# Attention and routed experts in fp32: the bonus on the diagonal of the score tile, logits from feature-major y

**Profile.** How to read it: one execution, slowest core, us unless ns; L and a number is a source line. 1 busy time by engine, 2 the same in 40 slices (tenths; PEclk the granted TensorE clock), 3 DMA queues, 4 the chain that set the end, 5 groups by cost and what they waited for, 6 DMA issues and landing times.

```text
span 778.1 us, 14875 instructions
## 1 busy us (share of the span) xinstructions
PE 696.8 (90%) x4629; PEld 617.4 (79%) x4630; DVE 290.8 (37%) x543; ACT 245.7 (32%) x550; POOL 227.1 (29%) x253
## 2 busy tenths in 40 slices
PE   2979898802899999999999949999999999999998
PEld 2779788701799999989999937898898888988987
DVE  7787888487522222342222212211202212122020
ACT  1545655531422222342222223313213123132121
POOL 9836666262211111101111035312303113033020
PEclk9889999955899999999999978999999999999999
DMA  7997997123511111151111111100110011010101
GB/s 199 287 270 216 273 272 255 52 81 100 196 41 41 41 48 42 50 162 40 43 48 41 42 52 40 31 31 31 31 41 21 26 40 30 36 30 21 41 1 40
DMA packets 32520, 65.84 MB, mean 85 GB/s; under 512 B 7600, under 2 KB 22064, under 8 KB 32480
## 3 DMA queue, kind: packets, MB, share of 16 engines
q1 hardware_dynamic: 21632, 44.29, 19.1%
q0 software_dynamic: 3648, 11.21, 5.1%
q10 hardware_dynamic: 7200, 9.83, 3.6%
HBM read 49.20 MB, written 16.12 MB: 84 GB/s over the span
## 4 chain that ended last, share of the span: by engine, by line
PE 73%; DVE 4%; issue 3%; DMA 2%; POOL 1%; ACT 1%; ACTq 0%; DVEq 0%; POOLq 0%
PE ps L1236 64%; PE ps L1262 3%; PE ps L1227 1%; DMA xg<-x_rows,idx_now 1%; PE ps L1288 1%; PE ps L1150 1%; PE ps L1145 1%; PE ps L1180 1%; PE ps L1121 1%; DVE totp L936 1%; DVE ob L983 0%; PE ps L1160 0%; DMA yg<-y_rows,idx_now 0%; POOL yg L563 0%; POOL h2l L580 0%
## 5 line engine op out<-in xcount | busy, mean ns | idle before, releaser
L1236 PE MATMUL ps<-yTh,minw_hi 128*128 128x512 f32 x324 | 129.0, 398 | 1.2 <-DVE yTl L1072 1.2
L1236 PE MATMUL ps<-yTh,minw_lo 128*128 128x512 f32 x324 | 127.2, 393 | 0.0
L1236 PE MATMUL ps<-yTl,minw_hi 128*128 128x512 f32 x324 | 127.1, 392 | 0.0
L580 POOL TENSOR_TENSOR h2l<-max,h2h 128x512 fp32r<-128x512 f32 x36 | 46.5, 1291 | 203.1 <-ACT h2h L735 203.1
L1079 DVE TENSOR_TENSOR max<-ps,max 128x512 f32<-128x512 f32 x36 | 24.9, 692 | 180.8 <-PE ps L1236 180.8
L1236 PEld LDWEIGHTS ps<-yTh,minw_hi 128*128 128x128 f32 x324 | 61.4, 190 | 13.6 <-DVE yTl L1072 1.6
L1236 PEld LDWEIGHTS ps<-yTh,minw_lo 128*128 128x128 f32 x324 | 61.3, 189 | 13.0
L1236 PEld LDWEIGHTS ps<-yTl,minw_hi 128*128 128x128 f32 x324 | 61.5, 190 | 12.2
L1236 PE MATMUL ps<-w1h,xTh 128*128 (+1 forms) x162 | 67.6, 417 | 3.5 <-ACT xTh L652 2.4
L1236 PE MATMUL ps<-w2h,hTh 128*128 x208 | 69.9, 336 | 0.8 <-DVE hTl L1053 0.8
L1236 PE MATMUL ps<-w2h,hTl 128*128 x208 | 69.9, 336 | 0.0
(11 more groups left out here) (184 smaller groups left out, 1255.6 us busy)
## 6 DMA issues: line engine op xcount, KB each, us to landing
rkv_sb<-in_rkv SPq DMA_DIRECT2D x24, 576.0 KB, 7.7
rkT<-in_rk_turned SPq DMA_DIRECT2D x48, 192.0 KB, 5.8
y_rows<-y_sb ACTq DMA_DIRECT2D x26, 192.0 KB, 1.9
x_rows<-y_sb ACTq DMA_DIRECT2D x24, 192.0 KB, 4.9
stage<-in_w SPq DMA_DIRECT2D x9, 512.0 KB, 4.5
out<-o_sb SPq DMA_DIRECT2D x24, 192.0 KB, 1.9
stage<-in_m_in SPq DMA_DIRECT2D x9, 384.0 KB, 5.4
stage<-in_w SPq DMA_DIRECT2D x6, 576.0 KB, 4.0
```

Source lines behind the costliest of these rows:

```text
L580: pool.tensor_tensor(h2l[:, f, :], max2[:, f % 2, :], h2h[:, f, :].bitcast(F32), ALU.subtract).then_inc(h2lo, 1)
L1236: last = pe.matmul(out_ap, a(k), b(k), start=(k == 0 and n == 0), stop=(k == chunks - 1 and n == 2))
```

**Old kernel.**

| what | value |
| --- | --- |
| time, median of 3 runs | 781.39 us (779.4 to 782.21) |
| time of the profiled execution | 781.32 us |
| its span | 778.1 us, mean granted TensorE clock 0.947 |
| TensorE busy over the span | 696.8 us (90%) |
| VectorE, ScalarE, GpSimd busy over the span | 290.8, 245.7, 227.1 us |
| scores of tile 3 start, scores of tile 20 start | 26.63 us, 124.20 us |
| 60 to 80 us: PE, DVE, ACT, POOL busy | 19.61, 16.43, 11.96, 11.19 us |
| scaling of r and k by VectorE (L807), 22 of them from 20 to 170 us | 29.6 us busy, 1348 ns each |
| last attention product ends, last logits taken from (L852) | 147.5 us, 157.15 us |

**Reference program.**

```python
def _attn_ref(r, k, v, w, u):          # B, H, S, D = 4, 8, 768, 48
    for t in range(S):
        kt, vt, rt = (k[:, :, t], v[:, :, t], r[:, :, t])
        cur = np.einsum('bhd,bhe->bhde', u[None] * kt, vt)
        y[:, :, t] = np.einsum('bhd,bhde->bhe', rt, state + cur)
        state = w[None, :, :, None] * state + np.einsum('bhd,bhe->bhde', kt, vt)

def _moe_ref(x, ...):                  # x = y of 3072 tokens x 384; 8 experts, 384 -> 1024 -> 384
    logits = x @ w_gate + modality_bias[modality_id]
    e_idx = np.argmax(logits, axis=1)  # one expert a token
    ...
    out[mask] = gate_w[mask, None] * (np.maximum(x[mask] @ w1[e], 0.0) @ w2[e])

def _moe2_ref(x, w1, w2, w3, w_out):   # 384 -> 768 -> 384
    return np.maximum(np.maximum(x @ w1, x @ w2), x @ w3) @ w_out
```

**Patch.**

- The bonus goes to the diagonal of the score tile. ScalarE writes the identity times the bonus of the head into `aT` (eight pieces of 128 x 128 for a tile), two tiles ahead; VectorE then copies the scores above the diagonal over it, and the product with v holds the bonus. `aT` gets a third buffer, `vb` goes, and x is a plain copy.
- The logits come from yT, which is there before x: four products with 8 output rows each, in four column groups of 32, one for each pair of heads; a copy; and one product with a stack of identities (`fold`) that adds the four parts. The turning of x and its copy go, and logits come one tile earlier.
- Odd pairs of heads hold their two heads in the other order in `state`, `rkT` and `wcol`, so that the state products of two neighbouring pairs lie on four different 64 x 64 tiles of TensorE. yT takes two banks of PSUM.
- GpSimd makes the products for the bonus two tiles ahead, and in front of the keys for the state.

```diff
-        aT = take_xh("aT", [P, 2, 2, NPAIR * P], 2 * DM)
+        aT = take("aT", [P, 3, 2, NPAIR * P])
...
-        PS, PYT, PYK, PKV, PX, PL = 0, 2, 3, 5, 6, 7
+        PS, PYT, PYK, PKV, PP, PL = 0, 2, 4, 5, 6, 7
         PR, PK, PA = 0, 1, 2
         ROWS = DP + D
+        PART = 32
+        PROWS = PART * (NPAIR - 1) + E
+
+        def head(a, rows):
+            return 2 * a + (rows ^ (a & 1))
+
+        def home(n, a):
+            return n ^ (a & 1)
...
+            def bonus_products(b, c, i):
+
                 pool.wait_ge(rkv_in[c], (b + 1) * 16)
-                if c < CB - 1:
-                    wait_from_first(pool, kv_done, b * (CB - 1) + (0, -1, 1, 2, 3)[c])
-                    pool.tensor_tensor(k_s[:, c % 2, :], kv, kdecay.rearrange("p h d -> p (h d)"),
-                                       ALU.mult).then_inc(ks_ready, 1)
                 wait_from_first(pool, rku_ready, i)
-                pool.tensor_tensor(rk, rkv_sb[:, c, 0:DM], kv, ALU.mult).then_inc(rk_made, 1)
+                pool.tensor_tensor(rk, rkv_sb[:, c, 0:DM], rkv_sb[:, c, DM:2 * DM], ALU.mult).then_inc(rk_made, 1)
                 pool.wait_ge(rk_made, i + 1)
                 wait_from_first(pool, bonus_ready, i - 1)
                 pool.tensor_tensor(rku[:, c % 2].rearrange("p h d -> p (h d)"), rk, u_sb,
                                    ALU.mult).then_inc(rku_ready, 1)
 
-            token_products(0, 0, 0)
+            def state_keys(b, c):
+                if c < CB - 1:
+                    wait_from_first(pool, kv_done, b * (CB - 1) + (0, -1, 1, 2, 3)[c])
+                    pool.tensor_tensor(k_s[:, c % 2, :], rkv_sb[:, c, DM:2 * DM], kdecay.rearrange("p h d -> p (h d)"),
+                                       ALU.mult).then_inc(ks_ready, 1)
+
+            bonus_products(0, 0, 0)
+            bonus_products(0, 1, 1)
+            pool.wait_ge(decay_ready, 1)
+            state_keys(0, 0)
 
             def tile(b, c, i):
-                if not (isinstance(i, int) and i + 1 >= NT):
-                    token_products(b + (c + 1) // CB, (c + 1) % CB, i + 1)
+                static = isinstance(i, int)
+                if not (static and i + 2 >= NT):
+                    bonus_products(b + (c + 2) // CB, (c + 2) % CB, i + 2)
+                if not (static and i + 1 >= NT):
+                    state_keys(b + (c + 1) // CB, (c + 1) % CB)
...
-            def v_bonus(i, c):
+            turned_decay = ps[:, PS, :].rearrange("p (q o n s) -> p q o n s", q=2, o=2, n=2)[:, :, :, :, 0:D]
+            decay_rows = kdecay.rearrange("p (q o n) d -> p q o n d", q=2, o=2)
+            act.activation(decay_rows[:, :, 0], turned_decay[:, :, 0], ACT.Copy)
+            for n in range(2):
+                last = act.activation(decay_rows[:, :, 1, n], turned_decay[:, :, 1, 1 - n], ACT.Copy)
+            last.then_inc(decay_ready, 1)
+
+            def bonus_diagonal(i, c):
                 act.wait_ge(bonus_ready, i + 1)
-                wait_from_first(act, x_ready, i - 1)
-                for h in range(H):
-                    last = act.activation(vb[:, c % 2, h, :], rkv_sb[:, c, 2 * DM + h * D:2 * DM + (h + 1) * D],
-                                          ACT.Copy, scale=bonus[:, c % 2, h:h + 1])
-                last.then_inc(vb_ready, 1)
+                wait_from_first(act, yT_done, i - 2)
+                for n in range(2):
+                    for a in range(NPAIR):
+                        h = head(a, n)
+                        last = act.activation(aT[:, c % 3, n, a * P:(a + 1) * P], ident[:, :],
+                                              ACT.Copy, scale=bonus[:, c % 2, h:h + 1])
+                last.then_inc(diag_ready, 1)
 
             def copy_yT(i, c):
                 act.wait_ge(yT_done, i + 1)
                 wait_from_first(act, y_done, i - 1)
-                act.activation(yT[0:ROWS, c % 2].rearrange("p a t -> p (a t)"), ps[0:ROWS, PYT, :],
+                wait_from_first(act, part_done, i - 1)
+                act.activation(yT[0:ROWS, c % 2].rearrange("p (q o) t -> p o q t", o=2),
+                               ps[0:ROWS, PYT:PYT + 2, 0:2 * P].rearrange("p o (q t) -> p o q t", q=2),
                                ACT.Copy).then_inc(yT_copied, 1)
 
             def store_x(i, c):
                 act.wait_ge(x_ready, i + 1)
                 act.dma_start(x_dram[bass.ds(i * P, P), :], x_sb[:, c % 2, :]).then_inc(x_stored[c % 2], 16)
 
-            def copy_xT(i, c):
-                act.wait_ge(xt_done, i + 1)
+            def copy_part(i, c):
+                act.wait_ge(part_done, i + 1)
                 wait_from_first(act, l_done, i - 1)
-                act.activation(xT[:, c % 2].rearrange("p c t -> p (c t)"), ps[:, PX, 0:DM], ACT.Copy).then_inc(xT_copied, 1)
+                act.activation(lpart[0:PROWS, c % 2], ps[0:PROWS, PP, 0:P], ACT.Copy).then_inc(part_copied, 1)
+
+            act.wait_ge(pool_const, 1)
+            bonus_diagonal(0, 0)
+            bonus_diagonal(1, 1)
 
             def tile(b, c, i):
                 static = isinstance(i, int)
-                v_bonus(i, c)
+                if not (static and i + 2 >= NT):
+                    bonus_diagonal(i + 2, c + 2)
                 copy_yT(i, c)
                 if not (static and i < 1):
                     store_x(i - 1, c - 1)
-                if not (static and i < 2):
-                    copy_xT(i - 2, c)
+                    copy_part(i - 1, c - 1)
...
             def sum_bonus(i, c):
                 dve.wait_ge(rku_ready, i + 1)
-                wait_from_first(dve, vb_ready, i - 1)
+                wait_from_first(dve, diag_ready, i - 1)
                 dve.tensor_reduce(bonus[:, c % 2, :], rku[:, c % 2], AX_X, ALU.add).then_inc(bonus_ready, 1)
 
             def mask(i, c):
 
-                wait_from_first(dve, yT_done, i - 1)
+                dve.wait_ge(diag_ready, i + 1)
                 for n in range(2):
                     dve.wait_ge(a_done, i + 1)
                     dve.nop(nofuse=True)
-                    dve.copy_predicated(aT[:, c % 2, n, :],
+                    dve.copy_predicated(aT[:, c % 3, n, :],
                                         later[:, :, :].rearrange("p h t -> p (h t)").bitcast(I32),
                                         ps[:, PS + n, :]).then_inc(masked, 1)
 
...
 
             def make_x(b, c, i):
                 dve.wait_ge(y_done, i + 1)
-                dve.wait_ge(vb_ready, i + 1)
-                wait_from_first(dve, xt_done, i - 1)
                 wait_from_first(dve, x_stored[c % 2], (b * (CB // 2) + c // 2) * 16)
-                dve.tensor_tensor(x_sb[:, c % 2, :].rearrange("p (h d) -> p h d", h=H),
-                                  ps[:, PYK, :].rearrange("p (h d) -> p h d", h=H)[:, :, 0:D],
-                                  vb[:, c % 2], ALU.add).then_inc(x_ready, 1)
+                dve.tensor_copy(x_sb[:, c % 2, :].rearrange("p (h d) -> p h d", h=H),
+                                ps[:, PYK, :].rearrange("p (h d) -> p h d", h=H)[:, :, 0:D]).then_inc(x_ready, 1)
 
             def take_logits(i):
                 dve.wait_ge(l_done, i + 1)
...
                                   tok_bias[:, bass.ds(i, 1), :].rearrange("p a e -> p (a e)"), ALU.add).then_inc(lg_ready, 1)
 
             scale_rkT(0, 0, 0)
+            sum_bonus(0, 0)
             scale_rkT(0, 1, 1)
+            sum_bonus(1, 1)
             dve.wait_ge(pool_const, 1)
-            dve.wait_ge(aT_zeroed, 1)
             mask(0, 0)
-            sum_bonus(0, 0)
 
             def tile(b, c, i):
                 static = isinstance(i, int)
@@ -869,12 +896,12 @@
                     update_state(b, c, i)
                 if not (static and i < 1):
                     make_x(b, c - 1, i - 1)
-                if not (static and i + 1 >= NT):
-                    sum_bonus(i + 1, c + 1)
-                if static and i == 3:
+                if not (static and i + 2 >= NT):
+                    sum_bonus(i + 2, c + 2)
+                if static and i == 2:
                     dve.wait_ge(pool_const, 2)
-                if not (static and i < 3):
-                    take_logits(i - 3)
+                if not (static and i < 2):
+                    take_logits(i - 2)
...
+                        h = head(a, n)
                         last = pe.matmul(ps[rows(n), PKV, a * D:(a + 1) * D], k_s[:, c % 2, h * D:(h + 1) * D],
                                          rkv_sb[:, c, 2 * DM + h * D:2 * DM + (h + 1) * D], start=True, stop=True)
                 last.then_inc(kv_done, 1)
...
                 if c > 0:
                     for a in range(NPAIR):
                         for n in range(2):
-                            pe.matmul(ps[rows(n), PYT, a * P:(a + 1) * P], state[rows(n), c % 2, a, :],
-                                      rkT[rows(n), c, 0, a, :], start=(a == 0), stop=False, skip_group_check=True)
+                            at = rows(home(n, a))
```

(107 more changed lines are left out.)

**Outcome.** The edit cost 8.5% of the run time.

The changed kernel takes 847.35 us (median of 4 runs, 846.47 to 847.9) against 780.39 us of the kernel before in the same series (778.16 to 782.21): ratio 1.0848, 95% interval 1.0812 to 1.0885. It is slower by 67 us. The 67 us arise ahead of the routing: in the profiled executions the last logits are taken by 224.94 us instead of 157.32.

A forecast was written before the change was run, and what follows sets the result against it. The attention stage was taken to set the end, paced by a ring through the engines' program order: start 24.5, 12 x 7.6 + 9 x 10.1 = 182, last tiles 10, 59 us more, 840; lowered to 838 us, range 812 to 860.

The forecast's parts named there:

- The round, found in the programs' order: Attention stage: ScalarE's diagonal of tile i+2 awaits VectorE's late bonus sum; yT copy and TensorE's next attend follow; 59 us more.
- The length of a plain tile, 7.6 us: Attention tile without weight split: 7.0 us with handoffs, about 8.6 at TensorE's lower clock; 7.6 taken, 12 times.
- A tile with a weight split, 10.1 us: Nine attention tiles where VectorE also waits for the weight split behind the diagonal: durations added to 10.1 us each.
- The two ends: Attention stage's start until about 24.5 us and last tiles 10 us, around the repeated tiles; logits at 217 instead of 157.
- The shorter end of the stage, put at 7 us: End of the attention stage: some 7 us cut, since logits no longer wait for x, its turn and its copy.
- The 2 us taken off the sum for a clock held up: Whole kernel: sum of 840 us lowered slightly to 838 us for clock held up.
- TensorE's saving, put at 0.85 us a tile: TensorE in attention: three transposes and three small products go, five small products come, state product maybe four abreast; 0.85 us saved.
- The way to the other side, 762 us: Attention stage: ring hides under existing waits, shorter TensorE work and stage end count, 24 x 0.5 + 7; faster 0.10.

**Why the prediction was right, and where its terms were off.**

**The main cause.** The changed kernel is 67 us slower (847.35 against 780.39 us) because the order of its engines' programs makes a closed round of one tile: VectorE sums the bonus of tile i+2 behind the state update of tile i and the x of tile i-1; ScalarE makes the diagonal of tile i+2 from it, and only then copies yT of tile i; TensorE's next attend waits for that copy; the next state update waits for attend. 21 rounds of 8.65 us replace tiles of 5.74, and all of the 67 us lie ahead of the last logits (224.94 against 157.32 us). This is shown from both sides. With the same work in another order (yT copy and weight split ahead of the diagonal, bonus sum ahead of the state update) the kernel took 768.89 us, 1.7% faster than before (ratio 0.9832, 0.9775 to 0.9889). And with only the order put into the kernel before, none of the change's new work, that kernel took 844.35 us (ratio 1.0805, 1.077 to 1.0839).

**The round, found in the programs' order.** The prediction followed each engine's `tile` line by line and asked what the first instruction of ScalarE's tile waits for. That held: ScalarE was idle for 120.8 us ahead of the diagonal, all for the bonus sum, and TensorE for 43.6 us ahead of the state products, all for the yT copy. The Trainium skill (PSUM — Partial Sum Buffer, Engine vs sequencer instructions) says that the queues of ScalarE, VectorE and GpSimd are strictly first in, first out; the trace agrees: in each of the 22 tiles that make a diagonal the yT copy stood behind its eight pieces, though its input was long there (one copy began at 100.33 us, and the products it copies had ended at 95.18).

**The length of a plain tile, 7.6 us.** Measured 8.5. The prediction had 7.0 at full clock and 8.6 at the lower one, and took a mean. The lower end was right: 7.00 us is what the round takes in a tile at full clock, seen when the scores were computed twice. The weight between them was wrong: with TensorE waiting some 2.3 us ahead of each attend, its granted clock was 0.64 from 30 to 220 us, and in 19 of the 21 rounds the products with v took 1.95 us (1.2 GHz) and not 1.08. This term was 12 x 0.9 = 11 us too small.

**A tile with a weight split, 10.1 us.** Measured 8.8. The prediction added durations one behind the other. In the trace of the changed kernel the split begins 2.98 us after the diagonal does and not 3.75.

```profile
89.02 0.69 ACT L633 ACTIVATE aT<-ident,bonus 128x128 f32<-128x128 f32 x2 [5.51 <-DVE bonus L843]
...
92.00 0.83 ACT L670 ACTIVATE minw_hi<-stage 128x768 f32 x1
```

ScalarE's next instruction begins before the last one ends, and the store's issue ran beside the diagonal; VectorE's rows overlap by about 0.1 us each in the same way. This term was 9 x 1.3 = 12 us too large, so the errors in the two terms cancel: 182 us were forecast for the 21 rounds, and 181.6 measured. That the sum was this close is luck.

**The two ends.** The prediction had the first round at 24.5 us; it began at 28.9. VectorE's program sums the bonus of tile 1, whose load GpSimd got only at 19.41 us, ahead of the mask of tile 0, and that mask now also needs tile 0's diagonal. With the sum of tile 1 put behind the mask, in a kernel without the round, the first attend began at 22.45 us instead of 25.10 (19.75 in the kernel before); the rest was not tested. The prediction had 10 us from the last round to the last logits; the trace has 14.5. The shorter end of the stage, put at 7 us, gave 4.8: from the last attend to the last logits 4.96 us instead of 9.78, because ScalarE's copy of the partial logits stands behind the store, which waits for x. Together these make the logits come at 225 us and not 217, and the kernel 847 us and not 840. The 2 us taken off the sum for a clock held up went the wrong way.

**TensorE's saving, put at 0.85 us a tile.** The size was right: at full clock the state products, turns of x and logit products took 1.08 + 0.49 + 0.73 us a tile before, and state products, logit parts and their sum 0.65 + 0.41 + 0.39 after. The four products abreast do what they should: 304 instructions took 13.3 us instead of 22.2. The Trainium skill (TensorEngine Tiling (Array Packing), Key Properties) has tiles of the array working in parallel, and here the trace agrees. But these four abreast showed no gain in the end: with them undone in the kernel whose order has no round the ratio to before was 0.9845 instead of 0.9832, inside either interval, and alone in the kernel before they took 784.77 us against 780.58 (ratio 1.0057, 1.0033 to 1.008).

**The way to the other side, 762 us.** The prediction named a round that hides under waits already there. It doesn't hide; but its price for the change's real gain was near: with the round removed the kernel took 768.89 us, 12 us less than before. In the profiled executions the span is 8.4 us shorter (769.7 against 778.1), and all of that lies ahead of the last logits (148.78 instead of 157.32 us), the shorter end's 4.8 among it. How the rest splits between the new bonus, the logits and the moved weight split was not separated.

**What failed in the experiments' own forecasts.** Two half-opened orders were forecast at 775 us or less and took 800.39 (bonus sum early) and 797.44 (bonus sum early and diagonal last). Each time one more leg was overlooked: the weight split behind the diagonal in the first, the diagonal behind a store that waits for x in the second. The waits of the kernel named it both times. The kernel with the scores made twice was forecast at 820 to 840 us and took 844.3: too few rounds were granted the full clock.

**What to carry to other kernels.**

When work is moved a tile ahead on an engine that runs in order, write down for its first instruction what it waits for, where in its own program the releasing engine gets there, and what stands behind the moved work; if the path comes back within one tile, its sum is the pace, however idle each engine looks. Put work whose result is needed late behind the copy that another engine waits for now, and sum or produce its input early. After opening one round, read the waits again before forecasting: the next shorter one is the new pace.

**What the runs showed of the hardware that was not expected.**

- Less work on TensorE can buy no time and come with less clock: with the state products alone made shorter in the kernel before, TensorE was busy for 102.8 instead of 106.8 us from 30 to 150 us, the granted clock over the span was 0.932 to 0.941 instead of 0.945 to 0.952, and the kernel was 0.57% slower. More work in its gaps (every score product of the changed kernel twice) came with a clock over the span of 0.910 to 0.925 instead of 0.880 to 0.887, at no cost in time (844.3 us; ratio 1.0813 against 1.0848).
- ScalarE writes 128 x 128 pieces scaled by a column back to back every 0.30 us, though each shows 0.388 us: eight took 2.44 us, where eight of 128 x 48 take 1.90.
